# Linear attention feeding two MLPs on one core: the first stage's work shared out anew between TensorE, ScalarE, VectorE and GpSimd

## What was changed

Of the chunks 1 to 5, GpSimd scales k in place of VectorE. The low part of x of the first five chunks is made by TensorE, which turns xT into the PSUM bank once more and adds minus the high part to it (a product with a negated identity), and ScalarE copies it out. The old state is added to the new sums by TensorE in PSUM (eight products with the identity), and no longer by VectorE. The low parts of U and of half of V move from GpSimd to VectorE. The six products of the identity before the scores are gone, and three are left of the six before the output.

```diff
-FILL_SCORES = 6
-FILL_OUTPUT = 6
+FILL_OUTPUT = 3
...
     gpsimd:
+            def grow_k(n):
+                k = fkq[:, n % RING, 1, :, :]
+                pool.wait_ge(scan_done, HP * (n + 1))
+                pool.wait_ge(k_in[n % RING], 16 * uses(n))
+                nc.gpsimd.tensor_tensor(k, k, growth[:, :, :], ALU.mult).then_inc(kd_done, 1)
...
             for n in range(CHUNKS):
                 ends_of(n)
-                if n == 3:
-                    pool.wait_ge(kd_done, 5)
-                    lo_of_U()
-                if n == 4:
-                    pool.wait_ge(kd_done, 6)
-                    lo_of_V(0)
-                if n == 5:
-                    pool.wait_ge(kd_done, 7)
-                    lo_of_V(1)
+                if n < NC - 1:
+                    grow_k(n + 1)
+                if n == NC - 1:
+                    lo_of_V()
...
     scalar:
+            def lo_of_x(n):
+                act.wait_ge(x_less, n + 1)
+                split_hi(nc, xs[1][:, n % NC, :], y_bank(n)[:, 0:C]).then_inc(x_lo, 1)
...
                     rows_of_kd(n)
+                    if n > 1:
+                        lo_of_x(n - 2)
                     seed(n + 1)
-                    exp(n + 2)
                     if n:
                         hi_of_x(n - 1)
+                    exp(n + 2)
                     gate(n + 2)
...
                 rows_of_kd(NC - 1)
+                lo_of_x(NC - 3)
                 hi_of_x(NC - 2)
                 keep_xT(NC - 1)
+                lo_of_x(NC - 2)
...
     vector, update_state:
-                if n % NC:
+                if n > NC and n % NC:
                     nc.vector.tensor_tensor(old, new, old, ALU.add).then_inc(state_added, 1)
...
     vector, alone:
                     scan(n + 1)
-                    grow_k(n + 1)
                     mask(n)
                     decay_q(n + 1)
-                    if n:
-                        lo_of_x(n - 1)
                     update_state(n)
+                    if n == 3:
+                        lo_of_U()
+                    if n == 4:
+                        lo_of_V()
                 mask(NC - 1)
                 scan(NC)
                 grow_k(NC)
-                lo_of_x(NC - 2)
                 lo_of_piece(0)
...
     tensor:
+            def less_x(n):
+                pe.wait_ge(minus_ready, 1)
+                pe.wait_ge(x_hi, n + 1)
+                for i in range(CT):
+                    nc.tensor.matmul(y_bank(n)[:, i * P:(i + 1) * P], xT[:, i, n % NC * P:(n % NC + 1) * P],
+                                     ident[:, :], start=i == 0, stop=False, is_transpose=True)
+                nc.tensor.matmul(y_bank(n)[:, 0:C], minus[:, :], xs[0][:, n % NC, :], start=False, stop=True)\
+                    .then_inc(x_less, 1)
...
     tensor, output_of:
+                    summed = 0 < n < NC
...
+                            if summed:
+                                nc.tensor.matmul(out, ident[rows, rows], state[rows, hp, r * D:(r + 1) * D],
+                                                 start=True, stop=False)
+                            mm = nc.tensor.matmul(out, kd_rows[:, hp, rows], v[:, n % RING, hp, first:first + D],
+                                                  start=not summed, stop=True)
...
     tensor, alone:
                 for n in range(NC):
-                    if n:
-                        fill_scores(n)
+                    if n > 1:
+                        less_x(n - 2)
                     scores_of(n)
                     if n:
                         turn_x(n - 1)
                     fill_output(n)
                     output_of(n)
                     if n < NC - 1:
                         turn_kd(n + 1)
+                less_x(NC - 2)
```

More of the change, by code:

```diff
@@ L37, with split_hi @@
 DECAY_MIN = 2.0 ** -62
-def split_hi(nc, out, src, func=ACT.Copy):
-    return nc.scalar.activation(out, src, func)
+def split_hi(nc, out, src, func=ACT.Copy, scale=1.0):
+    return nc.scalar.activation(out, src, func, scale=scale)
 def matmul_split(nc, out, lhs, rhs, start, stop):
@@ L89, in attention_and_first_mlp @@
         causal = sb("causal", [P, P])
+        minus = sb("minus", [P, P], F32R)
         ps_sc = ps("ps_sc", [P, 2, 512])
@@ L108, in attention_and_first_mlp @@
         x_hi, x_lo = sem("x_hi"), sem("x_lo")
+        minus_ready, x_less = sem("minus_ready"), sem("x_less")
         U_in, V_in = sem("U_in"), sem("V_in")
         w1_in, w2_in = [[sem(f"w{w}_in{i}") for i in range(4)] for w in (1, 2)]
-        w_hi, w_lo, piece_lo = sem("w_hi"), sem("w_lo"), sem("piece_lo")
+        w_hi, U_lo, V_lo, piece_lo = sem("w_hi"), sem("U_lo"), sem("V_lo"), sem("piece_lo")
         filled, hi_done, lo_done = sem("filled"), sem("hi_done"), sem("lo_done")
@@ L170, in sums_after @@
         def sums_after(n):
-            return n // NC * (NC - 2) + min(n % NC, NC - 2)
+            return (n // NC - 1) * (NC - 2) + min(n % NC, NC - 2)
         def y_bank(n):
@@ L202, in w2_piece @@
             return w[:, 3 * i:3 * i + 3, :]
-        U_LO, V_LO = 1, 3
         def sync(sp):
@@ L282, in ends_of, with lo_of_V @@
                 nc.gpsimd.tensor_copy(ends[:, n, :], fkq[:, n % RING, 0, :, P - 1]).then_inc(ends_done, 1)
[L284 to L289, removed]
+            def grow_k(n):
[3 more added lines that the diff above has]
+                nc.gpsimd.tensor_tensor(k, k, growth[:, :, :], ALU.mult).then_inc(kd_done, 1)
+            def lo_of_V():
                 pool.wait_ge(w_hi, 2)
-                cols = slice(half * NT, (half + 1) * NT)
-                nc.gpsimd.tensor_tensor(Vs[1][:, cols], V_raws[1][:, cols], Vs[0][:, cols].bitcast(F32),
-                                        ALU.subtract).then_inc(w_lo, 1)
+                pool.wait_ge(scores_done, NC)
+                nc.gpsimd.tensor_tensor(Vs[1][:, NT:S], V_raws[1][:, NT:S], Vs[0][:, NT:S].bitcast(F32),
+                                        ALU.subtract).then_inc(V_lo, 1)
             constants()
@@ L343, in hi_of_x, with minus_one @@
                 split_hi(nc, xs[0][:, n % NC, :], y_bank(n)[:, 0:C]).then_inc(x_hi, 1)
+            def lo_of_x(n):
+                act.wait_ge(x_less, n + 1)
+                split_hi(nc, xs[1][:, n % NC, :], y_bank(n)[:, 0:C]).then_inc(x_lo, 1)
+            def minus_one():
+                act.wait_ge(const_ready, 3)
+                split_hi(nc, minus[:, :], ident[:, :], scale=-1.0).then_inc(minus_ready, 1)
             def hi_of_U():
@@ L399, in alone @@
                 gate(1)
+                minus_one()
                 for n in range(NC - 1):
@@ L587, in lo_of_x, with lo_of_U, lo_of_V @@
                                         ALU.subtract).then_inc(x_lo, 1)
+            def lo_of_U():
+                dve.wait_ge(w_hi, 1)
+                hi, lo = U_parts[:, :, :, 0, :], U_parts[:, :, :, 1, :]
+                nc.vector.tensor_tensor(lo, U_raw_parts[:, :, :, 1, :], hi.bitcast(F32), ALU.subtract).then_inc(U_lo, 1)
+            def lo_of_V():
+                dve.wait_ge(w_hi, 2)
+                nc.vector.tensor_tensor(Vs[1][:, 0:NT], V_raws[1][:, 0:NT], Vs[0][:, 0:NT].bitcast(F32),
+                                        ALU.subtract).then_inc(V_lo, 1)
             def lo_of_piece(i):
@@ L699, in mix_x @@
                 if b == 0:
-                    pe.wait_ge(w_lo, U_LO)
+                    pe.wait_ge(U_lo, 1)
                 for n in range(NC):
@@ L713, in spread_mixed @@
                 if b == 0 and th == 0 and i == 0:
-                    pe.wait_ge(w_lo, V_LO)
+                    pe.wait_ge(V_lo, 2)
                 nc.tensor.matmul(out, mix[:, i * P:(i + 1) * P], Vs[0][:, th * NT:(th + 1) * NT],
@@ L762, in keep_busy @@
                     nc.tensor.matmul(out, ident[:, :], ident[:, :], start=True, stop=True)
-            def fill_scores(n):
-                unless_first(pe, mask_done, n - 1)
-                keep_busy(scores_banks(n)[:, 0, 0:P], FILL_SCORES)
             def fill_output(n):
@@ L830, in output_of @@
                             rows, first = slice(64 * r, 64 * r + D), (P - D) * r
-                            mm = nc.tensor.matmul(ps_yu[rows, 1, (2 * hp + r) * D:(2 * hp + r + 1) * D],
-                                                  kd_rows[:, hp, rows], v[:, n % RING, hp, first:first + D],
-                                                  start=True, stop=True)
+                            out = ps_yu[rows, 1, (2 * hp + r) * D:(2 * hp + r + 1) * D]
+                            if summed:
[3 more added lines that the diff above has]
+                                                  start=not summed, stop=True)
                 mm.then_inc(y_done, 1)
```

## The computation

```python
def _attn_ref(q, k, v, f_logit):          # each (4, 8, 768, 48), float32
    f = 1.0 / (1.0 + np.exp(-f_logit))
    for t in range(S):
        state = f[:, :, t, :, None] * state + np.einsum('bhd,bhe->bhde', k[:, :, t], v[:, :, t])
        y[:, :, t] = np.einsum('bhd,bhde->bhe', q[:, :, t], state)

def _moe_ref(x, U, V, w_ch1, w_ch2):
    xt = x.transpose(0, 2, 1)
    u = x + (xt @ U @ V).transpose(0, 2, 1)
    return u + np.maximum(u @ w_ch1, 0.0) @ w_ch2

def reference(**inputs):
    ...
    x = _moe_ref(x=x, **moe_kwargs)       # x: attention output as (4, 768, 384)
    return _moe2_ref(x=x, **moe2_kwargs)
```

## Baseline

| what | value |
|---|---|
| time, median of 3 runs | 704.83 us (702.90 to 706.04) |
| profiled execution: time, and its span | 704.04 us, 702.3 us |
| PE, DVE, ACT, POOL busy, share of the span | 98%, 58%, 34%, 12% |
| 20 to 30 us: PE, DVE, ACT, POOL busy | 10.00, 9.42, 5.16, 1.27 us |
| 30 to 40 us: PE, DVE, ACT, POOL busy | 10.00, 9.68, 6.79, 2.73 us |
| 10 to 50 us, four windows of 10 us: DMA share | 1.05, 0.93, 1.00, 1.02 |
| 10 to 50 us, the same: GB/s | 291, 275, 300, 311 |
| granted TensorE clock in each of these windows | 1.00 |

### One profiled run, no edit

How to read it: one execution, slowest core, us unless ns; L and a number is a source line. 1 busy time by engine, 2 the same in 40 slices (tenths; PEclk the granted TensorE clock), 3 DMA queues, 4 the chain that set the end, 5 groups by cost and what they waited for, 6 DMA issues and landing times.

```text
span 702.3 us, 13094 instructions
## 1 busy us (share of the span) xinstructions
PE 691.6 (98%) x5507; PEld 662.1 (94%) x5507; DVE 408.4 (58%) x731; ACT 238.3 (34%) x436; POOL 82.4 (12%) x95
## 2 busy tenths in 40 slices
PE   8999999999999999999999999999999999999997
PEld 7988899999999999999999999999989999998997
DVE  7989955548656548556525233286563555556254
ACT  6556623315423415423303212273033205213310
POOL 1111000000000000000000312134032003203000
PEclk9999999999999999999999999999999999999999
DMA  8991221312211212210002304220030030001001
GB/s 235 297 292 33 83 65 53 96 55 76 69 56 56 89 55 86 59 42 2 35 1 79 113 1 165 70 103 1 34 102 1 1 120 17 1 32 37 1 1 70
DMA packets 28428, 48.84 MB, mean 70 GB/s; under 512 B 3040, under 2 KB 14528, under 8 KB 28368
## 3 DMA queue, kind: packets, MB, share of 16 engines
q1 hardware_dynamic: 25168, 43.27, 20.1%
q10 hardware_dynamic: 3200, 4.72, 1.9%
HBM read 38.54 MB, written 9.44 MB: 68 GB/s over the span
## 4 chain that ended last, share of the span: by engine, by line
PE 94%; DVE 3%; DMA 1%; ACT 1%; issue 1%; SPq 0%; DVEq 0%
PE ps_m L48 14%; PE ps_m L50 14%; PE ps_m L49 14%; PE psum L50 12%; PE psum L48 12%; PE psum L49 12%; PE ps_yu L809 4%; PE ps_sc L782 3%; PE ps_yu L831 1%; PE ps_m L704 1%; PE ps_m L762 1%; PE ps_sc L793 1%; PE ps_yu L693 1%; DMA v<-v_rows_dram 1%; PE ps_m L809 1%
## 5 line engine op out<-in xcount | busy, mean ns | idle before, releaser
L48 PE MATMUL ps_m<-uT_h,w_h 128*128 128x384 f32 x288 | 98.2, 341 | 0.8 <-DVE hid_l L513 0.8
L48 PE MATMUL ps_m<-hid_h,w_h 128*128 128x384 f32 x288 | 98.4, 342 | 0.0
L50 PE MATMUL ps_m<-hid_h,w_l 128*128 128x384 f32 x288 | 96.4, 335 | 0.0
L50 PE MATMUL ps_m<-uT_h,w_l 128*128 128x384 f32 x288 | 96.4, 335 | 0.0
L49 PE MATMUL ps_m<-uT_l,w_h 128*128 128x384 f32 x288 | 96.3, 334 | 0.0
L49 PE MATMUL ps_m<-hid_l,w_h 128*128 128x384 f32 x288 | 96.2, 334 | 0.0
L513 DVE SCALAR_TENSOR_TENSOR hid_l<-ps_m,hid_h 128x384 fp32r<-128x384 f32 x96 | 52.8, 554 | 58.5 <-ACT hid_h L42 58.5
L42 ACT ACTIVATE hid_h<-ps_m 128x384 fp32r<-128x384 f32 x96 | 46.6, 490 | 101.5 <-PE ps_m L50 101.4
L48 PE MATMUL psum<-w_sgT_h,vn_h 128*128 128x384 f32 x192 | 64.1, 334 | 0.0
L49 PE MATMUL psum<-w_sgT_l,vn_h 128*128 128x384 f32 x192 | 64.1, 334 | 0.0
L50 PE MATMUL psum<-w_sgT_h,vn_l 128*128 128x384 f32 x192 | 64.1, 334 | 0.0
(11 more groups left out here) (155 smaller groups left out, 1428.6 us busy)
## 6 DMA issues: line engine op xcount, KB each, us to landing
fkq<-fkq_dram SPq DMA_DIRECT2D x71, 224.0 KB, 3.0
v<-v_rows_dram SPq DMA_DIRECT2D x24, 256.0 KB, 4.3
w_raw<-moe_w_ch_dram SPq DMA_DIRECT2D x8, 576.0 KB, 6.4
x_dram<-stage ACTq DMA_DIRECT2D x8, 576.0 KB, 3.0
out_dram<-o_sb SPq DMA_DIRECT2D x24, 192.0 KB, 1.9
x_a<-x_dram SPq DMA_DIRECT2D x2, 1152.0 KB, 6.7
w_sgT_raw<-moe_w_sgT_dram SPq DMA_DIRECT2D x6, 384.0 KB, 6.3
x_b<-x_dram SPq DMA_DIRECT2D x2, 1152.0 KB, 7.5
```

Source lines behind the costliest of these rows:

```text
L48: nc.tensor.matmul(out, lh, rh, start=start, stop=False)
L50: return nc.tensor.matmul(out, ll, rh, start=False, stop=stop)
```

## On the chip

New time over old: 1.0182, so slower.

The kernel got slower: 717.35 us as the median of 4 runs (715.22 to 720.0) against 704.87 us of the kernel before; the ratio is 1.0182, with a 95% interval of 1.0160 to 1.0205. The forecast was 700.7 us. The profiled execution took 715.22 us, with a span of 713.5 us.

What follows compares the result with a forecast made beforehand. TensorE was taken to bound the first stage, then the mask: three full chunks 2.1, chunks 1 and 5 about 1.1 each, first mask 0.6, against 0.5 and 0.2, gave 4.1 us less: 700.7 us, range 698.6 to 703.6.

Steps and rivals of the forecast that it cites:

- the price of the state's products: In each chunk's state sums on TensorE, eight products adding the old state were to cost about 0.49 us, like the sums.
- I expect the clock to stay: In the first stage TensorE was to stay about 95% busy, so the clock was expected to stay.
- The rest of the sum: First-stage terms: full chunks, chunks 1 and 5 and first mask gain; low parts of U and x cost; 4.1 us less.
- A full chunk: In the first stage, a full chunk with the added products was to take some 6.25 us, 0.7 less.
- GpSimd's scaling of k: In the first stage's chunks, scaling k on GpSimd was to take 1.3 us by width, hidden under the mask.
- the mask was to bind: VectorE's mask was to end about 3.6 us after the sums, the output starting there instead of 4.8 after.
- The whole change: All terms of the first stage together were to make the kernel 4.1 us faster.
- Behind the stage it is nearly always busy, so the gain lasts: After the first stage TensorE is nearly always busy, so the 4.1 us gained there was to last.
- The other way that was named: DMA queues, full from 10 to 50 us, deliver no sooner; about 704.5 us results; chance of same time 0.40.
- The fill products: On TensorE in the first stage, taking nine fill products from each chunk was to save 2.0 us a chunk.

## Review

### Why the prediction was wrong

The main cause: adding the old state on TensorE with products over 48 rows, one between every two products over 128 rows, makes each of the 16 products of a chunk take 0.216 us, 3.47 us together, where 0.49 us had been there before. With these products spread over 112 rows and nothing else altered, the sums took 0.89 us and the kernel 701.3 us instead of 717.35.

**The step that failed** is the price of the state's products: "eight products for the old state, about 0.49 like the sums". The price came from a row of sums in which all products have the same 128 rows, and was given to a sequence that changes height at each step. A product costs 0.216 us where the heights alternate and, by the run with 112 rows, 0.056 on average where they do not (0.89 us for 16), so a change costs about 0.16 us. That difference holds two losses. With 112 rows, and in the kernel before, products of the two halves of the partitions start about 0.01 us apart and run side by side, two of them in 0.09 us; in the change each runs alone, and a pause stands ahead of the next. If a product alone took 0.09 us, the pause would be about 0.13 of the 0.216 us; this is an estimate from these figures, and no run parts the two. At 112 rows the price of the forecast was about right: 0.89 us is 0.40 more than 0.49. A run that left the 48 rows but put four products of a kind together at the start and the end had 10 changes in place of 16, and its sums took 2.36 us: 0.89 + 10 x 0.16 = 2.5 is near. That a product waits because it adds to the place in PSUM which the one before it wrote is ruled out: the products over 112 rows write the same places in the same order, and with the four products of a kind together the alternating ones took 0.22 us each though none wrote the place of the one before it. The Trainium skill says in "TensorEngine Tiling (Array Packing)", Key Properties, that changing the tiling mode, and not only the tile, drains the TensorE; the runs agree with that if 48 rows put the array into another mode than 112 and 128 rows do, which no row of the traces names. The four chunks with such sums lose 4 x (3.47 - 0.89) = 10.3 us.

**"I expect the clock to stay" failed too**, and for the same reason. The engine was to be about 95% busy, and the trace does book it as 95 to 100% busy; but the slow products are booked as busy without a gap, though each step takes four times the 0.056 us of the run with 112 rows. After the second, third and fourth run of slow sums the granted clock fell from 1.00, the 2.4 GHz level, to 0.50, the 1.2 GHz level: in three chunks turning k, the low part of x and the scores took 3.71 us (0.81 + 0.64 + 0.32 + 1.94) in place of 2.13, 1.6 us more each, 4.8 in all. With the fill products put back and the slow sums kept, the clock stayed at 1.00; with nine fill products a chunk gone and the state added by VectorE, it stayed at 1.00 as well, and so it did through the stage with sums of 2.36 us. In these runs the fall took both, few fill products and sums as slow as 3.47 us.

The two add up to 15.1 us. In the traces the first product of the token mixing starts at 59.99 us in the change and at 44.77 us with the 112 rows, 15.2 apart; the medians differ by 16.05 us, the profiled executions by 15.5.

**The rest of the sum held in the main.** A full chunk was to take 6.25 us, and took 6.13 to 6.20 with the 112 rows; GpSimd's scaling of k was to take 1.3 us under the mask, and took 1.28, with VectorE waiting for it 0.34 us at most; the mask was to bind, and between the fill products and the output TensorE stands idle for 0.23 to 0.28 us, while the mask ends. The chain books this time as "issue", so that the wait is for the mask is read from the times (the mask ends at 29.44, the output begins at 29.54). The whole change was to be worth 4.1 us (the terms as written add up to 4.2); with the one operand made taller it is worth 3.5 by the medians (ratio 0.9958, interval 0.9932 to 0.9985). "Behind the stage it is nearly always busy, so the gain lasts" held too: in the profiled executions the first product of the token mixing comes 4.9 us earlier than in the kernel before (44.77 against 49.71), somewhat more than forecast, and the last product of the program still does; the spans differ by 4.3 us.

**The other way that was named**, the DMA queues, is not what made the kernel slower: the longer stage gave the transfers more time, and their share between 40 and 45 us fell to 0.42. It is real all the same: with the state added by VectorE a wait of 2.3 us for the decay of chunk 6 appeared, and the chain ran over that load. The median of that kernel, 703.18 us, is 1.9 us above that of the one with 112 rows, with intervals that overlap; in the profiled executions its token mixing starts 0.9 us later (45.64 against 44.77). How much of this is the load and how much VectorE's own work was not separated.

**The fill products** were the largest term of the gain, 2.0 us a chunk. In the change as made, taking them out brought almost nothing where the clock fell: with all twelve back a chunk takes 10.43 us at the full clock, and without the nine it takes 10.31 with the clock fallen for a part of it. From the sums of chunk 1 to those of chunk 2, still at the full clock, it takes 8.71.

What stays open: why the clock falls behind the sums of chunks 2 to 4 and not already behind those of chunk 1. That the medians differ by 3.5 us where the stage is 4.9 us shorter goes with the clock behind the stage, though no run parts its share: the mean granted clock of the runs with 112 rows was 0.994 to 0.999, the lowest in the slowest run (705.87 us), and of the kernel before 0.997 to 1.000. The one kept trace with a fall there, of the run with four products of a kind together, lost 1.6 us by it.

### What to carry to other kernels

Price a product on TensorE by its neighbours, not by its size: ahead of putting short contractions between tall ones, look whether the row that gives the price has the same mix of heights, and if zeros fill the further rows, give both the same height, or put those of one kind together, which here did only a part (2.36 us instead of 3.47). A busy share near 100% does not say that the array works: equal steps of 0.2 us between products of 48 columns were the sign of it here. In this kernel fill products can go only as long as the work that takes their place keeps the granted clock up, so read that clock by short windows and not from the mean of the run, which here was still 0.991.

### What the runs showed of the hardware that was not expected

A change between a contraction over 48 rows and one over 128 rows cost about 0.16 us at full clock in these runs, while 112 and 128 rows can alternate without such a cost (0.09 us for two products). At one height the products of the two halves of the partitions ran side by side; where the heights alternated each ran alone. The slow products are booked as busy all the time, and the granted clock fell to 0.50 between 32 and 34 us, with a booked busy time of 5.00 us from 30 to 35.

With the first stage shortened to about 45 us the DMA queues stay full: their share was 1.02 to 1.08 from 20 to 50 us in the kernel with 112 rows, at 280 to 331 GB/s. The chain of that kernel runs over no load between 9 and 60 us, so that the queues would limit a still shorter stage is not shown.
